# A two-layer FFN in float32 pieces: layer 1's cosine chain of one step, and another order of the opening

**Profile.** One profiled execution on the slowest core, in us unless ns is written; L12 is line 12 of the kernel. 1 busy time (PEld: TensorE's weight loads), 2 busy tenths in 40 slices (PEclk: granted clock), 3 DMA queues, 4 the chain that ended last, 5 costly groups with the idle time before them and its releaser, 6 DMA issues.

```text
span 2425.9 us, 31338 instructions
## 1 busy us (share of the span) xinstructions
PE 2385.2 (98%) x10624; PEld 1960.3 (81%) x10624; DVE 1587.9 (65%) x1872; ACT 1619.6 (67%) x1970; POOL 1347.9 (56%) x589
## 2 busy tenths in 40 slices
PE   4999999999999999999999999999999999999998
PEld 3888888888888888878788888888888888888887
DVE  7888888888888888888864444444444444444443
ACT  5887888788888878878765555555555555555554
POOL 2555555555555555656665555555555555555554
PEclk9999999999999999999999999999999999999999
DMA  3010000000000000111110110110110100101100
GB/s 87 16 31 31 15 30 24 22 30 15 30 30 15 30 24 30 40 33 33 61 35 27 33 39 26 32 39 26 32 39 26 32 28 30 39 26 32 39 14 13
DMA packets 84607, 75.07 MB, mean 31 GB/s; under 512 B 26193, under 2 KB 63057, under 8 KB 84561
## 3 DMA queue, kind: packets, MB, share of 16 engines
q1 hardware_dynamic: 84561, 74.48, 10.0%
HBM read 45.10 MB, written 29.36 MB: 31 GB/s over the span
## 4 chain that ended last, share of the span: by engine, by line
PE 90%; POOL 4%; issue 3%; DVE 2%; ACT 2%; DMA 0%; SPq 0%; DVEq 0%; POOLq 0%; ACTq 0%
PE acc_a L273 27%; PE acc_b L279 18%; PE slot L254 9%; PE slot L255 9%; PE slot L257 9%; PE slot L256 9%; PE slot L258 9%; POOL g_lo L388 3%; PE slot L456 1%; PE slot L837 1%; DVE mixed L606 1%; ACT phase L550 0%; DVE g L662 0%; ACT phase L541 0%; DMA g<-in_moe_w_out 0%
## 5 line engine op out<-in xcount | busy, mean ns | idle before, releaser
L388 POOL TENSOR_TENSOR g_lo<-g,g_hi 128x1024 fp32r<-128x1024 f32 x512 | 1249.9, 2441 | 1048.5 <-DVE g_hi L376 876.8
L902 DVE SCALAR_TENSOR_TENSOR g<-phase,slot 128x1024 f32<-128x1024 f32 x256 | 312.6, 1221 | 613.9 <-ACT phase L873 595.8
L871 ACT ACTIVATE phase<-slot 128x1024 f32<-128x1024 f32 x256 | 263.4, 1029 | 495.7 <-PE slot L258 495.7
L662 DVE TENSOR_TENSOR g<-phase,slot 128x1024 f32<-128x1024 f32 x256 | 311.6, 1217 | 165.9 <-ACT phase L558 165.9
L254 PE MATMUL slot<-xa_hi,in_a_hi 128*128 128x512 f32 x1024 | 403.2, 394 | 12.3 <-DVE g L662 4.9
L541 ACT ACTIVATE phase<-slot 128x1024 f32<-128x1024 f32 x256 | 263.4, 1029 | 225.5 <-PE slot L258 224.6
L255 PE MATMUL slot<-xa_lo,in_a_hi 128*128 128x512 f32 x1024 | 399.6, 390 | 0.0
L256 PE MATMUL slot<-xa_hi,in_a_lo 128*128 128x512 f32 x1024 | 399.5, 390 | 0.0
L257 PE MATMUL slot<-xb,in_b_hi 128*128 128x512 f32 x1024 | 399.5, 390 | 0.0
L258 PE MATMUL slot<-xb,in_b_lo 128*128 128x512 f32 x1024 | 399.1, 390 | 0.0
L651 DVE SCALAR_TENSOR_TENSOR phase<-phase,slot 128x1024 f32<-128x1024 f32 x256 | 310.2, 1212 | 24.5 <-ACT phase L541 24.5
(11 more groups left out here) (81 smaller groups left out, 2427.3 us busy)
## 6 DMA issues: line engine op xcount, KB each, us to landing
x_raw<-mid SPq DMA_DIRECT2D x64, 256.0 KB, 2.8
out<-out_t SPq DMA_DIRECT2D x32, 384.0 KB, 2.6
x_raw<-in_x SPq DMA_DIRECT2D x32, 256.0 KB, 2.8
mid<-y_a SPq DMA_DIRECT2D x32, 256.0 KB, 2.1
mid<-y_b SPq DMA_DIRECT2D x32, 256.0 KB, 2.2
x_t<-mid SPq DMA_DIRECT2D x64, 128.0 KB, 3.2
x_raw<-in_x SPq DMA_DIRECT2D x64, 64.0 KB, 2.5
stage<-in_moe_w_out SPq DMA_DIRECT2D x4, 512.0 KB, 4.2
```

The costliest lines, as they stand in the source:

```text
L388: pool.tensor_tensor(g_lo[:, c % G_BUFS, :], g[:, c % 2, :], g_hi[:, c % G_BUFS, :].bitcast(F32), ALU.subtract).then_inc(s.g_lo_ready, 1)
L662: dve.tensor_tensor(g[:, c % 2, :], phase[:, n, :], slots[n][:], ALU.mult).then_inc(s1.g_ready, 1)
L902: dve.scalar_tensor_tensor(g[:, (c + LEAD) % 2, :], phase[:, n, :], 1.0, slots[n][:], ALU.subtract, ALU.max).then_inc(s2.g_ready, 1)
```

**Starting point.**

| what | value |
|---|---|
| time, median of 3 runs | 2428.25 us (2427.72 to 2429.96) |
| profiled execution | 2427.7 us, span 2425.9 us |
| granted TensorE clock, mean | 0.998 of full |
| busy share PE / DVE / ACT / POOL | 98% / 65% / 67% / 56% |
| PE idle before its lines, in total | input transposes 18.0 us, first products 4.9 + 4.7 + 1.7 + 1.1 us, second products 3.8 us |
| first matmul of a first product | 22.72 us |
| rounding L541, absolute value L550, sine L558 (ACT), mean | 1.03, 1.05, 1.06 us |
| subtraction L651, multiplication L662 (DVE), mean | 1.21, 1.22 us |
| copy to g_hi L376 (DVE), g_lo L388 (POOL), mean | 0.71, 2.44 us |
| 12 mixes of tile 0 in the opening (DVE, L606) | 6.43 us |

**Task.**

```python
# x: (4, 4096, 192); weight: (8, 7); both FFNs: w_in (192, 2048), w_out (2048, 192)
w = softmax(weight)                                 # 7 taps for each of 8 groups of 24 columns
x = causal_mix(x, w).reshape(16384, 192)            # weighted sum of 7 neighbours in sequence
h = x @ moe_w_in;   x = (h * np.cos(h)) @ moe_w_out       # layer 1
h = x @ moe2_w_in                                   # layer 2
g = np.where(h > 0, h, np.exp(np.minimum(h, 0)) - 1)
return g @ moe2_w_out
```

**Change tried.**

- Rounding: ScalarE adds 0.25 and writes an int32 (rounded by the conversion); VectorE subtracts 0.25 and h from it; ScalarE's sine follows with no absolute value and no pi/2. Rounding, subtraction, sine and multiplication of pair c + 3 all stand in step c.
- All copies to g_hi of layer 1 are on ScalarE (before: pairs 6 and 7 only).
- The weights are split unscaled; 1/(2 pi) goes into the taps and 2 pi into the output copy.
- The turn stands behind pair 6 in the order of slots, in step 3, and its take in step 4; the mixes stand in steps 5 to 8 and in 1 and 2 of the next tile; the split of the input in step 3.
- Opening: taps are loaded from ScalarE's queue, the sine's table is loaded by a warm-up, the first two pairs' products begin with the four matmuls that need xa_hi alone, and GpSimd makes the low parts of three weight pieces.

```diff
-ROUND = 1.5 * 2.0**23
+QUARTER = 0.25
...
-        s1 = Signals(sem, 1, hi_on_act=(6, 7))
+        s1 = Signals(sem, 1, hi_on_act=tuple(range(PAIRS)))
...
-        pieces1 = weight_pieces(layers[0], 1.0 / TWO_PI, TWO_PI)
-        pieces2 = weight_pieces(layers[1], 1.0, 1.0)
+        pieces1 = weight_pieces(layers[0])
+        pieces2 = weight_pieces(layers[1])
         pieces = pieces1 + pieces2
         PIECES = len(pieces1)
-        FIRST_PIECES, EARLY_PIECES = 2, 4
...
+        IN_PIECES, DVE_PIECES = 2, 4
...
+        def wait_split(eng, n):
+
+            if n <= DVE_PIECES:
+                eng.wait_ge(w_lo, n)
+            else:
+                eng.wait_ge(w_lo_pool, n - DVE_PIECES)
...
+        def first_part(pe, layer, slot, r, b, terms):
+
+            for half in range(2):
+                f = slice((2 * r + half) * P, (2 * r + half + 1) * P)
+                dst = slots[slot[r]][:, half * TOK:(half + 1) * TOK]
+                if "hi" in terms:
+                    mm = pe.matmul(dst, lhsT=layer.in_a_hi[:, f], rhs=xa_hi[:, b, :], start=True, stop=False)
+                    mm = pe.matmul(dst, lhsT=layer.in_a_lo[:, f], rhs=xa_hi[:, b, :], start=False, stop=False)
+                if "lo" in terms:
+                    mm = pe.matmul(dst, lhsT=layer.in_a_hi[:, f], rhs=xa_lo[:, b, :], start=False, stop=False)
+                if "b" in terms:
+                    mm = pe.matmul(dst, lhsT=layer.in_b_hi[:, f], rhs=xb[:, b, :], start=False, stop=False)
+                    mm = pe.matmul(dst, lhsT=layer.in_b_lo[:, f], rhs=xb[:, b, :], start=False, stop=True)
+            return mm
...
+            first_part(pe, layer, slot, r, t % 2, ("hi", "lo", "b")).then_inc(s.h_ready, 1)
...
         def hi_parts1(act, i, t):
 
             b, half = t % 2, TOK // 2
+            act.wait_ge(mix_step, i * (BATCH * MIX) + MIX * (t + 1) - 1)
             act.activation(xa_hi[:, b, :], mixed[:, 0, :], ACT.Copy).then_inc(s1.x_hi, 1)
+            act.wait_ge(mix_step, tiles(i, t + 1, MIX))
             act.activation(xb[0:DB, b, 0:half], mixed[0:DB, 1, 0:half], ACT.Copy)
             act.activation(xb[DB:P, b, half:TOK], mixed[DB:P, 1, 0:half], ACT.Copy)
             act.activation(xb[0:DB, b, half:TOK], mixed[DB:P, 1, 0:half], ACT.Copy).then_inc(s1.x_hi, 1)
...
-            act.activation(y_a[:], acc_a[:], ACT.Copy).then_inc(s1.y_a_ready, 1)
-            act.activation(y_b[:], acc_b[:], ACT.Copy).then_inc(s1.y_b_ready, 1)
+            act.activation(y_a[:], acc_a[:], ACT.Copy, scale=TWO_PI).then_inc(s1.y_a_ready, 1)
+            act.activation(y_b[:], acc_b[:], ACT.Copy, scale=TWO_PI).then_inc(s1.y_b_ready, 1)
...
+        TURN_PAIR = LEAD + 3
+        TURN_STEP, TAKE_STEP, HI_STEP = TURN_PAIR - LEAD, TURN_PAIR - LEAD + 1, TURN_PAIR - LEAD
         SPLIT_STEP = IT_PAIRS - PAIRS + 2
-        slot1, before1 = slot_plan(LEAD + 1)
+        slot1, before1 = slot_plan(TURN_PAIR)
+        first_turn = {0: slot1["turn"], 1: slot1[2]}
         slot2, before2 = slot_plan(LEAD, 1)
         assert slot2[0] == (slot1[PAIRS - 1] + 1) % 3
-        mix_steps = {3: 3, 4: 3, 5: 2, 6: 2, 7: 3, 8: 1}
+        mix_steps = {5: 2, 6: 2, 7: 2, 8: 2, 1: 3, 2: 3}
         assert sum(mix_steps.values()) == MIX
-        EARLY_MIX = -(-MIX // (LEAD + 1))
-
-        def is_late(c):
-
-
-            return c >= 1 and (c + LEAD) % PAIRS in (LEAD + 2, LEAD + 3)
+        EARLY_MIX = sum(n for k, n in mix_steps.items() if k > TAKE_STEP) // 2
+
+        def mixes_at(t, k):
+
+            if k not in mix_steps:
+                return t, range(0)
+            ks = list(mix_steps)
+            first = sum(mix_steps[n] for n in ks[:ks.index(k)])
+            return (t + 2 if k > TAKE_STEP else t + 1), range(first, first + mix_steps[k])
+
+        def turn_slot(i, t):
+
+            return slots[first_turn[t] if isinstance(i, int) and i == 0 and t < 2 else slot1["turn"]]
...
         def pe_layer1(pe):
             pe.wait_ge(ident_ready, 1)
             turn_input(pe, 0, 0)
+            pe.wait_ge(s1.x_hi, 1)
+            pe.wait_ge(w_lo, 1)
+            pe.wait_ge(x_taken, TAKES)
+            first_part(pe, layers[0], slot1, 0, 0, ("hi",))
             turn_input(pe, 0, 1)
-            pe.wait_ge(w_lo, FIRST_PIECES)
+            first_part(pe, layers[0], slot1, 1, 0, ("hi",))
+            pe.wait_ge(s1.x_lo, 1)
+            first_part(pe, layers[0], slot1, 0, 0, ("lo",))
+            pe.wait_ge(s1.x_hi, 2)
+            pe.wait_ge(s1.xb_lo, 1)
+            pe.wait_ge(w_lo, IN_PIECES)
+            first_part(pe, layers[0], slot1, 0, 0, ("b",)).then_inc(s1.h_ready, 1)
+            first_part(pe, layers[0], slot1, 1, 0, ("lo", "b")).then_inc(s1.h_ready, 1)
             pe.sem_inc(s1.g_free, G_BUFS)
 
             def step(i, c):
                 if c == 2 - LEAD:
                     pe.wait_ge(x_taken, 2 * TAKES)
-                if c == 0:
-                    pe.wait_ge(w_lo, EARLY_PIECES)
-                if is_late(c):
-                    second_product(pe, s1, layers[0], i, c)
-                if pair_exists(i, c + LEAD):
+                if c == 1:
+                    wait_split(pe, DVE_PIECES + IN_PIECES)
+                if c >= 2 - LEAD and pair_exists(i, c + LEAD):
                     t = (c + LEAD) // PAIRS
                     first_product(pe, s1, layers[0], slot1, before1, i, c + LEAD, x_taken,
-                                  tiles(i, t + 3, TAKES) if tile_exists(i, t + 2) else None)
-                if c >= 0 and pair_exists(i, c) and not is_late(c):
+                                  tiles(i, t + 2, TAKES) if tile_exists(i, t + 1) else None)
+                if c == 0:
+                    wait_split(pe, DVE_PIECES)
+                if c == PAIRS // 2:
+                    wait_split(pe, PIECES)
+                if c >= 0 and pair_exists(i, c):
                     second_product(pe, s1, layers[0], i, c)
                 t, k = body(c)
-                if c >= 1 and k == 1 and tile_exists(i, t + 2):
+                if c >= 1 and k == TURN_STEP and tile_exists(i, t + 2):
                     turn_input(pe, i, t + 2)
-                if c == 0:
-                    pe.wait_ge(w_lo, PIECES)
 
             return step
...
         def take_input(act, i, t):
 
-            turned = slots[slot1["turn"]]
-            act.wait_ge(x_turned, tiles(i, t + 1))
+            turned = turn_slot(i, t)
             if not (isinstance(i, int) and i * BATCH + t == 0):
                 act.wait_ge(mix_step, tiles(i, t, MIX))
             half = TOK // 2
             act.activation(x_t[:, :, 0:HALO], past[:, t % BATCH], ACT.Copy).then_inc(x_taken, 1)
+            act.wait_ge(x_turned, tiles(i, t + 1))
...
         def act_layer1(act):
-            act.wait_ge(past_zero, 1)
+            for part, p0, heads, n, h in tap_loads():
+                dst = taps[p0:p0 + heads * n, part, :]
+                src = weight[h:h + heads, :].rearrange("h (o k) -> h o k", o=1)
+                act.dma_start(dst, src.broadcast_to([heads, n, TAPS])).then_inc(taps_loaded, 16)
+            act.wait_ge(past_zero, 2)
             take_input(act, 0, 0)
 
             def hi_of_weights(m):
                 wait_stage(act, m)
-                act.activation(pieces[m][2], stage_view(m), ACT.Copy, scale=pieces[m][4]).then_inc(w_hi, 1)
+                act.activation(pieces[m][2], stage_view(m), ACT.Copy).then_inc(w_hi, 1)
 
 
             act.wait_ge(taps_step, 3)
             act.activation(taps[:], taps[:], ACT.Exp).then_inc(taps_exp, 1)
-            for m in range(EARLY_PIECES):
+            act.activation(warm[:], warm[:], ACT.Sin)
+            for m in range(DVE_PIECES):
                 hi_of_weights(m)
-            act.wait_ge(mix_step, MIX)
             hi_parts1(act, 0, 0)
             take_input(act, 0, 1)
+            hi_of_weights(DVE_PIECES)
 
             def round_turns(i, c):
 
...
                     return
                 n = slot1[c % PAIRS]
                 act.wait_ge(s1.h_ready, pairs(i, c + 1))
-                act.activation(phase[:, n, :], slots[n][:],
-                               ACT.Identity, bias=ROUND).then_inc(s1.inner, 1)
-
-            def fold(i, c):
+                act.activation(phase[:, n, :].bitcast(I32), slots[n][:],
+                               ACT.Identity, bias=QUARTER).then_inc(s1.inner, 1)
+
+            def cosine(i, c):
 
                 if not pair_exists(i, c):
                     return
                 n = slot1[c % PAIRS]
                 act.wait_ge(s1.reduced, pairs(i, c + 1))
-                act.activation(phase[:, n, :], phase[:, n, :], ACT.Abs).then_inc(s1.folded, 1)
-
-            def cosine(i, c):
-
-                if not pair_exists(i, c):
-                    return
-                n = slot1[c % PAIRS]
-                act.wait_ge(s1.folded, pairs(i, c + 1))
-                act.activation(phase[:, n, :], phase[:, n, :], ACT.Sin,
-                               bias=math.pi / 2, scale=-TWO_PI).then_inc(s1.func, 1)
```

(128 more changed lines are left out.)

10 lines of the change are left out of this document (2 added, 8 removed).

**Forecast.** The prediction took TensorE to bound layer 1's steady part at 37.27 us a tile, with VectorE's new cycle of 38.5 us stalling it. It summed 2428 - 11 + 38 = 2455 us and predicted 2452 us, range 2412 to 2470.

**After the run.** Run time went up by 0.94%.

The changed kernel takes 2451.49 us (median of 4, 2450.43 to 2451.98), the kernel before 2428.32 us beside it: ratio 1.0094, 95% interval 1.0076 to 1.0111, so 23 us slower. The profiled span is 2449.1 us, the mean granted TensorE clock 0.998 as before.

The account below looks back on a forecast made before the run.

Parts of the forecast that it names:

- The main cause: Layer 1's steady part: VectorE waits for each pair's sine before multiplying, so its cycle exceeds TensorE's tile and TensorE stalls.
- The steady loss: Layer 1's steady tiles: 38.5 us a tile against 37.27, about 1.2 to 1.3 us on some 30 tiles, 38 us.
- the mixing: VectorE's fourteen mixes per steady tile: two take 1.31 us, three 1.92, so fourteen about 8.1.
- the opening's mixes: Price within the strongest opposing case: steady mixes run at the opening's 0.54 us each, 1.6 us less per tile.
- The eight chains of 3.5 us: VectorE's steady cycle per pair: subtraction, sine wait, multiplication, 1.21 + 1.06 + 1.22 and hand-overs; eight times, 28.1 us.
- the extra 1.2 of step 3: Steady tile, step 3: the sine stands behind hi_parts1 and a g_hi copy, about 1.0 us more.
- the 1.4 of step 4: Steady tile, step 4: the input's take stands before the next rounding, so VectorE idles about 1.3 us more.
- The opening's gain: Opening: earlier loads, first two pairs multiplied before xa_lo, and a turn brought forward gain 11 us.
- taps and weights earlier: Opening: the change loads both earlier, one of the reasons for the 11 us gain.
- fewer later waits: Opening: fewer waits later on, but some new ones for g_lo behind GpSimd's weight splits; part of the 11 us gain.
- The way to the other side: Steady part: VectorE and ScalarE's cycle stays within the tile, kernel about 2416 us; faster by over 0.2% given 0.30.

**Why the prediction was right, and which of its terms were wrong.**

**The main cause, as forecast.** The kernel became 23 us slower, 17.8 of them in the 24 steady tiles of layer 1, because VectorE now waits for each pair's sine between its subtraction and its multiplication. Seven waits of 1.13 us or more per tile, in an in-order engine that must also do fourteen mixes, make its cycle 37.96 us, a little more than TensorE needs for a tile. TensorE stalls about 0.8 us once a tile, before pair 0's first product. Two comparisons show it. With two of the fourteen mixes cut to one column VectorE was spared 0.79 us a tile; the tile fell from 38.05 to 37.26 us and the time from 2451.5 to 2430.9. With GpSimd's g_lo (the low part of g) nearly taken away, the kernel took 2443.1 us with the mixes behind the multiplication and 2410.4 us with the same mixes during the sine; its tile was 38.05 us in the one and 36.95 in the other. What the change removed (ScalarE's absolute value, and 192 of VectorE's copies to g_hi, 137 us of work) had been off the path that sets the time.

**The steady loss was over-sized.** Forecast: 38.5 us a tile against 37.27, some 38 us in all. Measured: 38.05 against 37.31 over 24 tiles, 17.8 us. The term that was mis-sized is the mixing. The forecast took 1.31 us for two mixes and 8.1 us for fourteen, from the trace before; after the change they took 1.06 and about 7.0. In the kernel before, each such pair of mixes began in the last 0.46 us of a g_lo or less:

```profile
634.54 2.40 POOL L388 TENSOR_TENSOR g_lo<-g,g_hi 128x1024 fp32r<-128x1024 f32 x1 [3.02 <-ACT g_hi L383]
```

This g_lo ends at 636.94 us, and the two mixes that the forecast priced began at 636.51. All 60 pairs of its later tiles stood so: most took 1.31 us, and 1.09 where only the last 0.16 us of a g_lo was met. The 90 of the changed kernel met no g_lo and took 1.06. So the price was read where GpSimd was in the way, and carried over to an order in which it isn't. The forecast's own other price, the opening's mixes, was nearer; it set it at 0.54 us each and 1.6 us less per tile, but fourteen at 0.54 are 7.6 us, 0.5 less than 8.1. The eight chains of 3.5 us, the extra 1.2 of step 3 (1.0 forecast) and the 1.4 of step 4 (1.3) were right. The output copy's 0.5 us in step 7 was not counted: 8 x 3.48 + 7.0 + 1.24 + 1.36 + 0.5 = 37.9 us.

**A second loss was not forecast.** Tiles 25 to 31, which also split layer 2's weights, took 232.7 us and not 227.4. In the changed order GpSimd's split of a weight piece falls on three narrow mixes: they took 2.50 us in each of these six tiles and 1.46 in the others. With g_lo nearly gone the split came earlier, the mixes took 1.45, and the six tiles 226.4 us. With 1.1 us in the opening this is nearly all of the 8 us between the two times.

**The opening's gain did not come.** Forecast: 11 us less. Measured: tile 1 began 1.8 us later than before. Two steps failed. First, the forecast had the change load "taps and weights earlier". SyncE did issue the first weight load at 2.48 us and not at 6.73, but the taps came later: sent from ScalarE's queue beside the bulk loads of SyncE's, they were there at 13.9 us and not at 8.3, and the whole mixing started 5.6 us late. Back on SyncE's queue (in the kernel with the mixes during the sine) they were there at 8.35 us, the first product began 2.9 us earlier and the kernel took 2645.2 us and not 2647.7; the rest was lost behind the fourth weight piece, which ScalarE copies before the input and which it awaited until 20.2 us. Pair 4's product, forecast at about 35 us, began at 39.90, still 5.4 us earlier than before. Second, "fewer later waits": TensorE waited 3.7 us twice at 59 and 64 us for VectorE, whose chain in the first tile had mixes in it that GpSimd held up (four took 6.3 us, beside a weight split and a g_lo). TensorE ran at a granted clock of 0.85 between 40 and 75 us, its matmuls at 0.63 us and not 0.39 for a while after those waits. The kernel before also had mixes of the first tile held up (four took 4.3 us, twice), so what the collision alone cost in the opening isn't shown; with g_lo nearly gone from the first steps on, tile 1 began at 70.02 us for 71.10.

**So the sum was right by luck in part.** 12.8 us of gain were missing and 15 us of loss. They cancelled: 2455 in the sum, 2452 predicted (the 3 us between them were given no reason), 2451.5 measured. Direction and mechanism were right, neither size was.

**The way to the other side** was that VectorE's cycle stays within the tile. Its condition was missed by 0.7 to 1.1 us: 38.05 us against the 37.31 of before and the 36.95 that TensorE needs without stalls.

**What the forecast did not see.** The obvious repair, mixing during the sine, made the kernel 196 us slower (2647.7 us): that wait is just when GpSimd makes g_lo. Two mixes took 3.2 us there, 1.06 elsewhere, and 1.2 when g_lo was cut to 64 columns. So the order subtraction, multiplication, mixes keeps the mixes out of g_lo's way and pays for it with the idling. Undoing the one-step chain on VectorE, with ScalarE's copy to g_hi behind the sine, gave 2541.8 us: ScalarE then idled 1.29 us a pair for the subtraction, a tile of 40.9 us. ScalarE was not overloaded by the eight copies: with all of them on it, the kernel with the mixes during the sine and g_lo nearly gone had a tile of 36.95 us. The run with one copy back on VectorE (2565.8 us) can't say it, since its mixes collided with g_lo.

What stays open: why the kernel before took 37.31 us a tile where 36.95 were possible, without a listed wait before its products, and how much each of the opening's parts cost. Of the 1.7 us won back in layer 1's last tile, 1.1 is a wait for the input's low part before layer 2's first product, which the kernel before had and the changed one has not.

**What to carry to other kernels.**

When two engines hand a tile to each other twice within one step, add up each engine's cycle with its waits for the other, not its busy time: here VectorE was 60% busy over the span, 73% in the steady part of layer 1 (649 of 892 us), and yet set the pace of that layer. Before filling such a wait, look what a third engine does in it; before moving an operation to another engine's order, add up that engine's cycle too. Before carrying the duration of an operation over from a trace, look what ran beside it there. A small load that everything waits for belongs ahead of the bulk loads; here, issuing it from another queue at the same time did not put it ahead.

**What the runs showed of the hardware.**

- VectorE's mixes, which read two tensors in SBUF, stand still while a GpSimd operation on SBUF runs (g_lo, or the split of a weight piece): a 512-column mix started 0.93 us into a g_lo took 1.94 us, two mixes beside a g_lo 3.2 us in place of 1.06, two that met two g_lo's 4.1 us, three of 256 columns beside a weight split 2.50 in place of 1.46, and two that began 0.45 us before a g_lo's end 1.31. The other way round g_lo took 2.88 us in place of 2.40 when a mix had started before it. VectorE's subtraction and multiplication, with one operand in PSUM, took 1.21 to 1.22 us in the mean of every run, with or without g_lo beside them.
- The Trainium skill, "SBUF — State Buffer", section "Who interferes with whom", says the same in general: a VectorE instruction with two SBUF inputs contends with a GpSimd instruction that reads SBUF, the order of issue decides which of the two blocks, and a VectorE instruction with at most one SBUF input, outside the two-port modes, does not contend with GpSimd. The traces here agree with each of the three, by the numbers above.
- Six tap loads of 0.2 to 3.3 KB, issued from ScalarE's queue from 0.75 us on while SyncE's queue loaded 64 to 512 KB pieces, were all there at 13.9 us (14.5 in another run); issued from SyncE's queue from 2.3 us on, ahead of the weights, at 8.3.
- ScalarE's output in int32 took 1023 ns where float32 took 1029, and VectorE's subtraction from an int32 operand 1215 where 1212.
